# Routing tokens by one-hot matmuls and row gathers, and splitting one expert's weights on two other engines

## The chip, the cores and the metric

The kernel runs on one core of a Trainium2 chip. Its five engines run their own instruction queues and meet at semaphores: TensorE (PE, with its weight loads as PEld), VectorE (DVE), ScalarE (ACT), GpSimd (POOL) and SyncE (SP), which here only issues DMAs. The metric is device time in microseconds (us) of one execution, lower is better; the time before is the median of three runs, 513.67 us.

## The reference, cut to what matters

Three stages run one after the other: a gated linear attention over 1536 tokens of 320 values, a dense feed-forward stage, and a mixture of eight experts of which each token uses one.

```python
h = x @ w_in                                   # 1536x320 @ 320x2048
g = h * np.tanh(softplus(h))
x = g @ w_out                                  # 2048 -> 320
logits = x @ w_gate
e_idx = np.argmax(logits, axis=1)
gate_w = softmax(logits)[arange, e_idx]
eom = sigmoid(x @ w_output_gate)
for e in range(8):
    mask = e_idx == e
    h = np.maximum(x[mask] @ w1[e], 0.0)       # 320 -> 1024
    out[mask] = gate_w[mask, None] * eom[mask, e, None] * (h @ w2[e])
```

## The kernel before, in words

**Precision.** Each fp32 operand of a large matmul is split into a high part (rounded to TensorE's fp32r format) and a low part (source minus high part), so that one product takes three matmuls (`three`, L1205 to L1207). Splitting a piece of weights is therefore two instructions: a rounding copy ("hi") and a subtraction ("lo"). An expert has six pieces of up to 128x1024 (three of w1, three of w2). SP loads them through two staging buffers (`stage`), and the load of a piece waits until the piece two before it has its lo part (`piece_lo`).

**Attention stage** (to about 100 us). SP loads tiles, and between them the weights of the feed-forward stage. At the end of its loads SP also writes 19 blocks of padding rows to the buffer `scattered` in HBM (L389).

**Feed-forward stage** (to about 300 us). Four groups of 384 tokens, 16 slices of the hidden dimension each. In the first group ACT and DVE also split expert 0's pieces (`first_hi`, L652, and `first_lo`, L919). ACT's first such copy waits for the load of that piece. At the end of each group POOL keeps the three result tiles (`x2_new`) in SBUF (`keep_x2`, L492). After its last clamp POOL splits pieces 0 to 2 of expert 1 (L439 hi, L441 lo), while the last slices are still going through ACT, DVE and PE.

**Routing** (300 to 333 us). DVE finds each token's expert, PE counts ranks with matmuls, DVE turns that into a destination row `pos`, and POOL scatters the 12 tiles of tokens, with scale and token number as two more columns, to `scattered` (L518). Rows of one expert are contiguous there and padded to blocks of 128. Meanwhile ACT and DVE split pieces 3 to 5 of expert 1 and 0 to 2 of expert 2 (`HELPED`, L687 and L1022).

**Expert stage** (333 us to the end). There are 19 blocks of 128 rows (`BLOCKS`). The inputs of the reference give the eight experts 2, 2, 3, 3, 1, 2, 2 and 2 blocks, and the two spare ones are computed with expert 7's weights, so block 15 is expert 7's first. For each block b, ACT loads the rows (L691), PE transposes them (`turn_rows`), multiplies by w1 (`expert_hidden`), transposes the hidden rows (`turn_hidden`) and multiplies by w2 (`expert_back`). Weights have three slots. `expert_hidden(b)` waits until all six pieces of the block's expert are split. POOL splits the rest of expert 2 (pieces 3 to 5), then experts 3 to 7 one after the other, each half as soon as its slot is free (the `marker` instruction L535 is the first of each half), and only then scatters the 19 output blocks to `out` (L543).

Of the kernel before, what the change touches and what calls it, by code (L numbers as in the profile page):

```python
# [53 lines left out]
ROW = DM + 2  # L54
# [4 lines left out]
CONSTS = 13  # L59
# [14 lines left out]
HELP_2 = 3  # L74
START_WARM = (2, 5, 6, 4)
WARM_EXPERTS = (6, 4)

def build_program(nc, qT, kT, k_tok, v_tok, i_gate, f_gate, o_gate, w_in, w_out, w_gates, w1, w2, out):
# [13 lines left out]
    wts = at("wts", [P, SLOTS * SLOT], F32R, 0)  # L92
    W_IN_HI, W_IN_LO = SLOT, SLOT + NKC * FF
# [27 lines left out]
    x2 = at("x2", [P, GTILES, TOKENS], F32, XT0)  # L121

    y_all = at("y_all", [P, BLOCKS, DM], F32, XT0)
    o = XT0 + 4 * BLOCKS * DM
    xs = at("xs", [P, ROW], F32, o); o += 4 * ROW + 24
# [41 lines left out]
    ones_b = small("ones_b", [P, P], BF16)  # L167
    x2T = small("x2T", [P, NKC * P], F32)
# [9 lines left out]
    tok_i = small("tok_i", [P, TILES], I32)  # L178
    ones8 = small("ones8", [P, EXPERTS], F32)
    row_scale = small("row_scale", [P, BLOCKS], F32)  # L180
    row_tok = small("row_tok", [P, BLOCKS], U32)
    blk_i = small("blk_i", [1, BLOCKS], I32)
# [5 lines left out]
    pad_rows = small("pad_rows", [P, ROW], F32)  # L188
# [4 lines left out]
    def routing(name, shape, dtype):  # L193
        t = small(name, shape, dtype)
        assert o <= R0 + 4 * GTOK * 12
        return t
# [15 lines left out]
    top, top_score, den_e, z_sel, ez, s_den, scale_t, pos_f = col  # L212


    scattered = nc.dram_tensor("scattered", (BLOCKS * P, ROW), F32, kind="Internal").ap()

    with ExitStack() as ctx:
# [8 lines left out]
        RANK_PS, COUNT_PS = 0, 1  # L226
# [8 lines left out]
        pads_out, pad_built = sem("pads_out"), sem("pad_built")  # L235
# [21 lines left out]
        x2_act, x2_dve, x2_kept = sem("x2_act"), sem("x2_dve"), sem("x2_kept")  # L257
        x2_turned, x2T_done, logits_made, logits_done = sem("x2_turned"), sem("x2T_done"), sem("logits_made"), sem("logits_done")
        route, shifted_done, exps_done, z_done, ez_done = sem("route"), sem("shifted_done"), sem("exps_done"), sem("z_done"), sem("ez_done")
        mask_done, ranked, pos_done, tables_done, tok_written = sem("mask_done"), sem("ranked"), sem("pos_done"), sem("tables_done"), sem("tok_written")  # L260
        rows_out, rows_in = sem("rows_out"), sem("rows_in")
        xb_turned, xb_hi, xb_lo, row_kept = sem("xb_turned"), sem("xb_hi"), sem("xb_lo"), sem("row_kept")
# [28 lines left out]
        def piece_number(e, j):  # L291
            return MISH_PIECES + e * PIECES_PER_EXPERT + j
# [110 lines left out]
        def _(pool):  # L403
# [108 lines left out]
            pool.wait_ge(pads_out, 16 * BLOCKS)  # L512
            pool.wait_ge(pos_done, 1)
            pool.wait_ge(tok_written, 2)
            pool.wait_ge(x2_kept, GROUPS)
# [6 lines left out]
            n_split += len(HELPED)  # L522
            pool.wait_ge(piece_lo, n_split)
            for j in range(HELP_2, PIECES_PER_EXPERT):
                expert_piece(2, j)
# [14 lines left out]
            for b in range(BLOCKS):  # L540
                pool.wait_ge(ey_done, b + 1)
                pool.wait_ge(row_kept, 2 * b + 2)
# [8 lines left out]
        def _(act):  # L551
# [117 lines left out]
            keep_acc(GROUPS - 1)  # L669
            for i in range(GTILES):  # L670
# [10 lines left out]
            act.wait_ge(y_made, GROUPS * FCH)  # L681
# [46 lines left out]
            with act.Fori(1, BLOCKS - 2) as b:  # L728
                act_block(b)
# [692 lines left out]
```

## Time and profile before

| What | Value |
|---|---|
| median of three runs | 513.67 us (512.80 to 515.52) |
| profiled execution, its own time | 512.53 us |
| its span, first to last instruction | 510.8 us |
| busy share of the span | PE 88%, PEld 80%, DVE 58%, ACT 45%, POOL 44% |
| mean granted TensorE clock | 0.957 of full speed |
| share of the chain that ended last | PE 80%, DVE 5%, DMA 4%, POOL 3% |

The span is 1.7 us shorter than the profiled execution's own time; the median of the runs is 1.1 us above that time. The busy shares are means over three stages with different limits, so they do not say what a change in one stage is worth.

### The profile page before, as it was taken

What the parts mean: (1) busy time and instruction counts of PE and PEld (TensorE: products, weight loads), DVE (VectorE), ACT (ScalarE), POOL (GpSimd) and SP (SyncE); (2) the same over time, 40 slices, a digit from 0 to 9 for tenths busy, and PEclk for the clock granted to TensorE, in tenths of its full rate; (3) what the DMA queues carried; (4) which work ended last, traced back from release to release, by engine and by line L of the source; (5) the groups of instructions that cost most, each with busy time, mean ns of one, the idle gap of its engine ahead of it and who ended that gap; (6) DMA issues with size and microseconds to landing.
All of it is one profiled execution on the core that took longest, in us unless ns stands there. A gap on an engine that the chain in (4) does not pass through costs nothing.

```text
span 510.8 us, 9823 instructions
## 1 busy us (share of the span) xinstructions
PE 451.0 (88%) x2926; PEld 410.8 (80%) x2927; DVE 295.6 (58%) x669; ACT 229.8 (45%) x502; POOL 226.6 (44%) x236
## 2 busy tenths in 40 slices
PE   2999999969999999999999770089999999999993
PEld 1588888959998998999899760048989898989893
DVE  4477787689986677667766836223343434343431
ACT  3655554188876567557666522222232323232310
POOL 2354454122122112111211554755978888978601
PEclk9999999989999999999999975589999999999998
DMA  8566666912120000000000024862454455543200
GB/s 237 158 185 158 190 185 182 252 44 57 51 80 3 0 1 1 0 0 0 0 0 0 8 71 132 251 182 61 136 165 137 129 171 131 152 139 96 89 9 0
DMA packets 39721, 49.08 MB, mean 96 GB/s; under 512 B 16012, under 2 KB 32784, under 8 KB 39696
## 3 DMA queue, kind: packets, MB, share of 16 engines
q1 hardware_dynamic: 34932, 39.68, 28.5%
q10 hardware_dynamic: 3276, 5.15, 3.6%
q0 software_dynamic: 1488, 3.95, 2.1%
q8 instruction: 12, 0.20, 0.2%
q14 instruction: 13, 0.11, 0.1%
HBM read 41.59 MB, written 8.22 MB: 98 GB/s over the span
## 4 chain that ended last, share of the span: by engine, by line
PE 80%; DVE 5%; DMA 4%; issue 3%; POOL 3%; SPq 2%; ACT 1%; DVEq 0%; POOLq 0%; ACTq 0%
PE ps L1205 18%; PE ps L1207 17%; PE ps L1206 17%; PE ps L1146 3%; PE ps L1359 3%; POOL scattered L518 3%; PE ps L1086 3%; PE ps L1112 2%; PE ps L1221 2%; PE ps L1219 2%; PE ps L1153 2%; PE ps L1334 2%; PE ps L1332 2%; SPq L389 2%; PE ps L1246 2%
## 5 line engine op out<-in xcount | busy, mean ns | idle before, releaser
L441 POOL TENSOR_TENSOR wts<-stage,wts 128x1024 fp32r<-128x1024 f32 (+3 forms) x48 | 106.0, 2209 | 31.2 <-DVE xtile L851 28.2
L487 POOL TENSOR_SCALAR u_buf<-u_buf 128x384 f32<-128x384 f32 x64 | 33.9, 530 | 149.4 <-ACT u_buf L617 149.1
L1205 PE MATMUL ps<-wts,g_hi 128*128 128x320 f32 x192 | 61.3, 319 | 12.6 <-DVE g_lo L900 9.4
L883 DVE SCALAR_TENSOR_TENSOR n_buf<-u_buf 128x384 f32<-128x384 f32 x64 | 35.6, 556 | 45.1 <-POOL u_buf L487 45.1
L1207 PE MATMUL ps<-wts,g_lo 128*128 128x320 f32 x192 | 60.8, 317 | 0.0
L1206 PE MATMUL ps<-wts,g_hi 128*128 128x320 f32 x192 | 60.6, 315 | 0.0
L617 ACT ACTIVATE u_buf<-ps 128x384 f32<-128x384 f32 x64 | 31.3, 489 | 54.2 <-PE ps L1221 54.2
L1205 PE MATMUL ps<-wts,hT 128*128 x152 | 48.6, 319 | 1.7 <-DVE hT L1048 1.7
L1205 PEld LDWEIGHTS ps<-wts,g_hi 128*128 128x128 f32 x192 | 37.3, 194 | 14.4 <-DVE g_lo L900 10.4
L710 ACT ACTIVATE hT<-ps 128x512 fp32r<-128x512 f32 x38 | 20.7, 596 | 61.8 <-PE ps L1359 61.8
L1086 PE MATMUL ps<-mask_neg,ident_b 128*128 128x512 bf16 x59 | 22.1, 443 | 28.9 <-DMA scattered<-x,pos 24.6
L1207 PE MATMUL ps<-wts,hT 128*128 x152 | 47.0, 309 | 0.0
L1206 PE MATMUL ps<-wts,hT 128*128 x152 | 46.9, 309 | 0.0
L1205 PE MATMUL ps<-xT,wts 128*128 (+1 forms) x128 | 45.3, 354 | 0.0
L1206 PE MATMUL ps<-xT,wts 128*128 (+1 forms) x128 | 43.5, 340 | 0.0
L1207 PE MATMUL ps<-xT,wts 128*128 (+1 forms) x128 | 43.4, 339 | 0.0
L439 POOL TENSOR_SCALAR wts<-stage 128x1024 fp32r<-128x1024 f32 (+2 forms) x36 | 35.9, 998 | 14.3 <-DMA stage<-w 13.6
L1043 DVE COPY h_row<-ps 128x512 f32<-128x512 f32 x19 | 13.1, 691 | 45.5 <-PE ps L1334 45.5
L900 DVE TENSOR_TENSOR g_lo<-g_buf,g_hi 128x384 fp32r<-128x384 f32 x64 | 39.4, 618 | 0.0
L631 ACT ACTIVATE g_hi<-g_buf 128x384 fp32r<-128x384 f32 x64 | 33.6, 524 | 9.7 <-PE ps L1207 9.3
L1207 PEld LDWEIGHTS ps<-wts,g_lo 128*128 128x128 f32 x192 | 37.4, 195 | 0.0
L1206 PEld LDWEIGHTS ps<-wts,g_hi 128*128 128x128 f32 x192 | 37.3, 194 | 0.0
(204 smaller groups left out, 1119.5 us busy)
## 6 DMA issues: line engine op xcount, KB each, us to landing
stage<-w SPq DMA_DIRECT2D x16, 512.0 KB
stage<-w SPq DMA_DIRECT2D x16, 480.0 KB
stage<-w SPq DMA_DIRECT2D x16, 256.0 KB
scattered<-pad_rows SPq DMA_DIRECT2D x19, 161.0 KB, 4.6
xs<-scattered ACTq DMA_DIRECT2D x19, 161.0 KB, 2.3
stage<-w SPq DMA_DIRECT2D x8, 320.0 KB
stage<-w_out SPq DMA_DIRECT2D x5, 480.0 KB
stage<-w_in SPq DMA_DIRECT2D x4, 512.0 KB
```

Of the source, the lines that this page charges most:

```text
L439: pool.tensor_scalar(hi, src, 1.0, 0.0, ALU.mult, ALU.add).then_inc(piece_hi, 1)
L441: pool.tensor_tensor(lo[:], src[0:rows], hi[0:rows].bitcast(F32), ALU.subtract).then_inc(piece_lo, 1)
L487: pool.tensor_scalar(u_buf[b][:], u_buf[b][:], E20, 0.0, ALU.min, ALU.max).then_inc(c_done, 1)
L617: act.activation(u_buf[b][:], ps[:, H_PS + m % 4, 0:GTOK], ACT.Exp).then_inc(u_done, 1)
L631: act.activation(g_hi[b][:], g_buf[b][:], ACT.Copy).then_inc(hi_done, 1)
L710: act.activation(hT[:, 0, k * 512:(k + 1) * 512], ps[:, EHT_PS + k, :], ACT.Relu).then_inc(ht_hi, 1)
L883: dve.scalar_tensor_tensor(out=n_buf[b][:], in0=u_buf[b][:], scalar=2.0, in1=u_buf[b][:], op0=ALU.add, op1=ALU.mult).then_inc(n_done, 1)
L900: dve.tensor_tensor(g_lo[b][:], g_buf[b][:], g_hi[b][:].bitcast(F32), ALU.subtract).then_inc(lo_done, 1)
L1086: pe.matmul(ps[:, bank, :].rearrange("p (h t) -> p h t", t=P), ident_b[:], mask_neg[:].unsqueeze(1).to_broadcast([P, 4, P]), start=True, s ...
L1205: pe.matmul(out, lhs[0], rhs[0], start=first, stop=False)
L1206: pe.matmul(out, lhs[0], rhs[1], start=False, stop=False)
L1207: return pe.matmul(out, lhs[1], rhs[0], start=False, stop=last)
```

## The change

It replaces how tokens get to their experts' blocks, and who splits which weights.

- The padding writes and the 12 scatters are gone, and so are the two extra columns. The feed-forward results go to an HBM buffer `x2d` in token order (three stores from SP, the last two from ACT) instead of into SBUF by POOL.
- DVE builds one-hot tables from `pos` (row in the block, and block), and PE multiplies them (`by_rows`, two sums of 12 matmuls), which gives for each row of each block its token number (`src_tok`, `row_tok`) and, from a second sum, its scale (`row_scale`).
- POOL gathers the rows of each block from `x2d` straight into `y_all` (`load_rows`, 19 gathers), from where PE transposes them.
- Expert 1's weights are loaded raw, after the last feed-forward hidden matmul, into the half of its slot that later holds the lo parts. ACT makes all six hi parts, DVE all six lo parts in place (`split_raw`), after `x_lo(0)`. The second `expert_hidden` waits for all of them.
- POOL splits all six pieces of expert 2, between the gathers, and no weights before the routing.
- TensorE's loop over blocks is written out, and six warming matmuls in place of six and four stand ahead of the first block.

```diff
@@ SP, after the loads of the attention stage
-            sp.wait_ge(pad_built, 2)
-            for b in range(BLOCKS):
-                sp.dma_start(scattered[b * P:(b + 1) * P, :], pad_rows[:]).then_inc(pads_out, 16)
...
+            expert_loads(0, range(PIECES_PER_EXPERT))
+            expert_loads(RAW + 1, range(2))
+            for n in range(GROUPS - 1):
+                store_x2(n)
+            sp.wait_ge(h_made, GROUPS * FCH)
+            for j in range(PIECES_PER_EXPERT):
+                _, _, dst = raw_piece(j)
...
@@ POOL, after the clamps
-            pool.wait_ge(h_made, GROUPS * FCH)
-            expert_piece(1, 0)
-            expert_piece(1, 1)
-            keep_x2(GROUPS - 1)
-            expert_piece(1, 2)
...
-            for t in range(TILES):
-                n, i = t // GTILES, t % GTILES
-                pool.indirect_dma_start(
-                    out=scattered, out_offset=bass.IndirectOffsetOnAxis(ap=pos[:, t:t + 1], axis=0),
-                    in_=x2[:, i, n * GTOK:n * GTOK + ROW], in_offset=None).then_inc(rows_out, 16)
...
-            for j in range(HELP_2, PIECES_PER_EXPERT):
-                expert_piece(2, j)
+            def load_rows(b):
+                if b >= XS_SEMS:
+                    pool.wait_ge(rows_in[b % XS_SEMS], 16 * (b // XS_SEMS))
+                pool.indirect_dma_start(
+                    out=y_all[:, b, :], out_offset=None, in_=x2d,
+                    in_offset=bass.IndirectOffsetOnAxis(ap=src_tok[:, b:b + 1], axis=0)).then_inc(rows_in[b % XS_SEMS], 16)
+            pool.wait_ge(x2_out, 16 * (GROUPS + 1))
+            pool.wait_ge(src_ready, 1)
+            for b in range(4):
+                load_rows(b)
+            for j in range(3):
+                expert_piece(RAW + 1, j)
+            for b in range(4, 8):
+                load_rows(b)
+            for j in range(3, PIECES_PER_EXPERT):
+                expert_piece(RAW + 1, j)
+            for b in range(8, BLOCKS):
+                load_rows(b)
             pool.wait_ge(tables_done, 1)
@@ DVE, after pos
+            then(dve.tensor_tensor(at_blk[:, :, 0, :], iota_blk[:].unsqueeze(1).to_broadcast([P, TILES, BLOCKS]),
+                                   blk_of[:].unsqueeze(2).to_broadcast([P, TILES, BLOCKS]), ALU.is_equal))
...
+            dve.wait_ge(rows_found, 1)
+            then(dve.tensor_copy(tok_f[:], found[:, 2, :]))
...
+            row_scales()
             x_lo(0)
+            keep_scales()
+            for j in range(PIECES_PER_EXPERT):
+                split_raw(j)
             dve_block(0)
@@ PE, the expert stage
+            pe.wait_ge(scales_hot, 3)
+            by_rows(SCALE_PS, s_blk).then_inc(scales_found, 1)
             pe.wait_ge(tables_done, 1)
-            pe.wait_ge(rows_out, 16 * TILES)
-            keep_warm(EY_PS, WARM_EXPERTS[0])
+            keep_warm(EY_PS, WARM_EXPERTS)
             turn_rows(0)
-            keep_warm(EY_PS, WARM_EXPERTS[1])
             expert_hidden(0, weights_of(0), pieces_for(0))
             turn_rows(1)
             turn_hidden(0)
+            pe.wait_ge(raw_lo, PIECES_PER_EXPERT)
             expert_hidden(1, weights_of(1), pieces_for(1))
```

POOL's queue before, from the scatters to the first half of expert 3 (`stage` is a staging buffer, `x` the kept tokens; L439 is a hi part, L441 a lo part):

```order
L518 DMA scattered<-x_74,pos 2432x322 x12
L439 TENSOR_SCALAR wts<-stage_89 128x960
L441 TENSOR_TENSOR wts<-stage_89,wts 128x960
L439 TENSOR_SCALAR wts<-stage_88 128x960
L441 TENSOR_TENSOR wts<-stage_88,wts 128x960
L439 TENSOR_SCALAR wts<-stage_89 128x640
L441 TENSOR_TENSOR wts<-stage_89,wts 128x640
L531 TENSOR_LOAD ends_tab
L531 ISA x2
L534 REGISTER_ALU
L535 TENSOR_TENSOR marker<-ident 1x8
```

The same place now, behind the first four gathers and the first three pieces of expert 2 (L537 is a gather, L477 a hi part, L479 a lo part):

```order
L537 DMA y_all<-x2d,src_tok 128x320 x4
L477 TENSOR_SCALAR wts<-stage_88 128x960
L479 TENSOR_TENSOR wts<-stage_88,wts 128x960
L477 TENSOR_SCALAR wts<-stage_87 128x960
L479 TENSOR_TENSOR wts<-stage_87,wts 128x960
L477 TENSOR_SCALAR wts<-stage_88 128x640
L479 TENSOR_TENSOR wts<-stage_88,wts 128x640
L537 DMA y_all<-x2d,src_tok 128x320 x11
L559 TENSOR_LOAD ends_tab
L559 ISA x2
L562 REGISTER_ALU
L563 TENSOR_TENSOR marker<-ident 1x8
```

So 19 gathers and six pieces stand between `src_tok` and expert 3, where 12 scatters and three pieces stood between `pos` and expert 3.

DVE's queue now, between the routing tables and the first block's hidden rows (`col_154` is the scale of each token, `raw` expert 1's weights):

```order
L1059 TENSOR_TENSOR s_blk<-at_blk,s_part 128x12x19 [waits route]
L1059 TENSOR_TENSOR s_blk<-at_blk,s_part 128x12x19 x2
L1077 TENSOR_TENSOR xbT<-ps,xbT 128x256 [waits xb_hi]
L1080 TENSOR_TENSOR xbT<-ps,xbT 64x128
L1066 COPY s_sum<-ps 128x19 [waits scales_found]
L1067 TENSOR_TENSOR s_sum<-ps,s_sum 128x19 [waits route]
L1068 TENSOR_TENSOR row_scale<-ps,s_sum 128x19 [waits route]
L1073 TENSOR_TENSOR wts<-raw,wts 128x1024 [waits raw_hi,route]
L1073 TENSOR_TENSOR wts<-raw,wts 128x1024 [waits raw_hi] x2
L1073 TENSOR_TENSOR wts<-raw,wts 128x960 [waits raw_hi] x2
L1073 TENSOR_TENSOR wts<-raw,wts 128x640 [waits raw_hi]
L1087 COPY h_row<-ps 128x512 [waits eh_made]
```

The six subtractions moved from the time of the scatters to behind the first block's rows, ahead of the copy of its hidden rows.

## Rows read from the trace of the kernel before

**Rows 1.** Windows: length, PE, PEld, DVE, ACT, POOL busy, clock, DMA share, GB/s.

```profile
292.30:299.30 7.00, 5.62 (x20) 5.22 (x21) 4.27 (x3) 0.52 (x1) 3.38 (x2) 0.52 0.50 145
332.90:336.90 4.00, 4.00 (x11) 1.65 (x12) 0.21 (x2) 0.16 (x1) 3.36 (x3) 0.50 0.65 194
440.00:460.00 20.00, 20.00 (x118) 17.88 (x117) 7.65 (x18) 5.03 (x10) 16.68 (x11) 1.00 0.48 134
```

**Rows 2.** PE timeline, routing to second block: start, us, instruction, [idle before <-releaser].

```profile
307.74 0.50 PE L1309 MATMUL ps<-mask_b,ones_b 128*128 128x8 bf16 x12
332.89 2.72 PE L1086 MATMUL ps<-mask_neg,ident_b 128*128 128x512 bf16 x6 [24.65 <-DMA scattered<-x,pos]
...
338.15 0.49 PE L1205 MATMUL ps<-wts,xbT 128*128 x1 [0.40 <-DVE xbT L1036]
...
344.76 0.50 PE L1205 MATMUL ps<-wts,xbT 128*128 x1 [0.68 <-issue]
```

**Rows 3.** PE timeline, first matmul of block 15.

```profile
464.80 0.48 PE L1205 MATMUL ps<-wts,xbT 128*128 x1
```

**Rows 4.** POOL timeline, from the scatters to the first output block.

```profile
311.88 1.19 POOL L518 DMA_INDIRECT scattered<-x,pos  x1 [6.02 <-DVE pos L1000]
313.38 2.87 POOL L518 DMA_INDIRECT scattered<-x,pos  x1 [0.30 <-issue]
...
328.82 0.96 POOL L518 DMA_INDIRECT scattered<-x,pos  x1 [0.30 <-issue]
...
348.83 0.19 POOL L535 TENSOR_TENSOR marker<-ident 1x8 f32<-1x8 f32 x1 [8.48 <-PE ps L1334]
...
357.27 1.05 POOL L439 TENSOR_SCALAR wts<-stage 128x1024 fp32r<-128x1024 f32 x1 [1.11 <-DMA stage<-w]
...
361.61 0.19 POOL L535 TENSOR_TENSOR marker<-ident 1x8 f32<-1x8 f32 x1 [0.80 <-PE ps L1207]
...
370.84 0.19 POOL L535 TENSOR_TENSOR marker<-ident 1x8 f32<-1x8 f32 x1
...
417.53 0.19 POOL L535 TENSOR_TENSOR marker<-ident 1x8 f32<-1x8 f32 x1 [0.82 <-PE ps L1334]
...
462.81 1.01 POOL L543 DMA_INDIRECT out<-y_all,row_tok  x1 [0.15 <-issue]
```

**Rows 5.** Timeline of all engines, start of the feed-forward stage.

```profile
85.14 9.41 SPq L389 DMA_DIRECT2D scattered<-pad_rows  x19
...
100.44 0.29 DVE L799 TENSOR_TENSOR xT<-ps,xT 64x128 fp32r<-64x128 f32 x1
...
102.35 0.49 ACT L652 ACTIVATE wts<-stage 128x340 fp32r<-128x340 f32 x1 [2.39 <-DMA stage<-w]
```

**Rows 6.** Timeline of all engines, end of the feed-forward stage.

```profile
286.56 0.55 DVE L900 TENSOR_TENSOR g_lo<-g_buf,g_hi 128x384 fp32r<-128x384 f32 x1
...
289.31 2.52 POOL L441 TENSOR_TENSOR wts<-stage,wts 128x1024 fp32r<-128x1024 f32 x1
289.55 2.69 DVE L900 TENSOR_TENSOR g_lo<-g_buf,g_hi 128x384 fp32r<-128x384 f32 x1
...
292.30 0.42 PE L1205 MATMUL ps<-wts,g_hi 128*128 128x320 f32 x1 [3.06 <-DVE g_lo L900]
...
300.27 0.31 PE L1207 MATMUL ps<-wts,g_lo 128*128 128x320 f32 x1
```

**Rows 7.** DVE timeline, end of the routing.

```profile
310.77 0.17 DVE L1000 CAST pos<-col 128x12 uint32<-128x12 f32 x1
...
311.24 0.30 DVE L1004 TENSOR_TENSOR cmp<-ends,blk_f 1x152 f32<-1x152 f32 x1
...
313.12 0.17 DVE L1013 TENSOR_SCALAR need_tab<-e_of 1x19 int32<-1x19 f32 x1
313.20 2.21 DVE L1022 TENSOR_TENSOR wts<-stage,wts 128x960 fp32r<-128x960 f32 x2
```

**Rows 8.** Scatter line L518 by itself: time from issue to landing.

```profile
DMA to landing us min/median/max: 2.9/4.5/6.6
```

More of the change, by code:

```diff
@@ L53 @@
 SLOT = 2 * HALF
-ROW = DM + 2
 V1 = HD + 1
@@ L58 @@
 PAD_TOKEN = 4096.0
-CONSTS = 13
+CONSTS = 16
+RAW = 1
+XS_SEMS = 4
 NR = TILES * HEADS
@@ L92, in build_program @@
     wts = at("wts", [P, SLOTS * SLOT], F32R, 0)
+    raw = at("raw", [P, HALF], F32, 4 * (RAW * SLOT + HALF))
     W_IN_HI, W_IN_LO = SLOT, SLOT + NKC * FF
@@ L177, in build_program @@
     pos = small("pos", [P, TILES], U32)
-    tok_i = small("tok_i", [P, TILES], I32)
+    p_int = small("p_int", [P, 1], I32)
     ones8 = small("ones8", [P, EXPERTS], F32)
@@ L181, in build_program @@
     row_tok = small("row_tok", [P, BLOCKS], U32)
+    src_tok = small("src_tok", [P, BLOCKS], U32)
+    iota_row = small("iota_row", [P, P], I32)
+    iota_blk = small("iota_blk", [P, BLOCKS], I32)
+    iota_tile = small("iota_tile", [P, TILES], I32)
+    p_col = small("p_col", [P, 1], F32)
     blk_i = small("blk_i", [1, BLOCKS], I32)
@@ L212, in build_program @@
     top, top_score, den_e, z_sel, ez, s_den, scale_t, pos_f = col
-    scattered = nc.dram_tensor("scattered", (BLOCKS * P, ROW), F32, kind="Internal").ap()
+    row_i, blk_of = (routing(n, [P, TILES], I32) for n in ("row_i", "blk_of"))
+    s_rest = routing("s_rest", [P, TILES], F32)
+    s_part = routing("s_part", [P, 3, TILES], BF16)
+    at_row = routing("at_row", [P, TILES, P], BF16)
+    at_blk = routing("at_blk", [P, TILES, 3, BLOCKS], BF16)
+    s_blk = at("s_blk", [P, TILES, 3, BLOCKS], BF16, x2T_at)
+    tok_f = routing("tok_f", [P, BLOCKS], F32)
+    pad_f = routing("pad_f", [P, BLOCKS], F32)
+    s_sum = routing("s_sum", [P, BLOCKS], F32)
+    x2d = nc.dram_tensor("x2d", (TOKENS, DM), F32, kind="Internal").ap()
     with ExitStack() as ctx:
@@ L234, in build_program @@
         piece_in = [sem("piece_in0"), sem("piece_in1")]
-        pads_out, pad_built = sem("pads_out"), sem("pad_built")
+        raw_in = [sem(f"raw_in{j}") for j in range(PIECES_PER_EXPERT)]
+        raw_hi, raw_lo = sem("raw_hi"), sem("raw_lo")
         consts, prep, selx_built = sem("consts"), sem("prep"), sem("selx_built")
@@ L669, in _ @@
             keep_acc(GROUPS - 1)
+            last = (GROUPS - 1) * GTOK
+            act.wait_ge(x2_act, 2 * GROUPS)
+            act.dma_start(x2d[last:last + 2 * P, :].rearrange("(i p) n -> p i n", p=P), x2_new[:, 0:2, :]).then_inc(x2_out, 16)
+            act.wait_ge(x2_dve, GROUPS)
+            act.dma_start(x2d[last + 2 * P:TOKENS, :], x2_new[:, 2, :]).then_inc(x2_out, 16)
             for i in range(GTILES):
@@ L1065, in dve_block @@
                 hT_lo(b)
-            keep_row(0)
+            row_scales()
             x_lo(0)
+            keep_scales()
+            for j in range(PIECES_PER_EXPERT):
+                split_raw(j)
             dve_block(0)
@@ L1300, in _ @@
             pe.wait_ge(mask_done, 1)
+            for t in range(TILES):
+                mm = pe.matmul(ps[:, COUNT_PS, 0:EXPERTS], ones_b[:], mask_b[:, t, :], start=(t == 0), stop=(t == TILES - 1))
+            mm.then_inc(counted, 1)
             for t in range(TILES - 1):
@@ L1306, in _, with by_rows @@
             pe.matmul(ps[:, RANK_PS, 0:NTE], tri_b[:], mask_b[:].rearrange("p t e -> p (t e)"), start=False,
-                      stop=True, skip_group_check=True)
-            for t in range(TILES):
-                mm = pe.matmul(ps[:, COUNT_PS, 0:EXPERTS], ones_b[:], mask_b[:, t, :], start=(t == 0), stop=(t == TILES - 1))
-            mm.then_inc(ranked, 1)
+                      stop=True, skip_group_check=True).then_inc(ranked, 1)
+            def by_rows(bank, blocks):
+                for t in range(TILES):
+                    if bank == TOK_PS and t % (TILES // 2) == 0:
+                        pe.wait_ge(rows_hot, 3 + t // (TILES // 2))
+                    mm = pe.matmul(ps[:, bank, 0:3 * BLOCKS], at_row[:, t, :], blocks[:, t].rearrange("p k b -> p (k b)"),
+                                   start=(t == 0), stop=(t == TILES - 1))
+                return mm
+            by_rows(TOK_PS, at_blk).then_inc(rows_found, 1)
             def weights_of(b):
```

181 lines of the change are left out of this document (95 added, 86 removed).

## The prediction

> **What bounds the kernel now.** I read the timeline of TensorE first. It stands still for 24.65 us, until the last scatter lands [rows 2]; this is the gap that the change is aimed at. Then I asked what follows the gap. In a window of the expert stage PE is busy 20.00 of 20 us and POOL 16.68 [rows 1]: PE bounds that stage, but POOL is not far behind, and I followed its timeline to the end. POOL starts expert 3 at 348.83, after 8.48 us in which it waited for PE to free the slot, and ends expert 7 at 462.66 (462.81 less 0.15) [rows 4]. PE's first block of expert 7, block 15, starts at 464.80 [rows 3]. So the work on weights that POOL does in a row has 2.1 us to spare at its end. Whatever makes POOL start expert 3 later than 348.83 by more than that, less the waits inside, is paid at the end of the kernel, however early PE starts.
>
> I number the steps on the old time axis.
>
> **1. Padding writes gone.** SP issues them from 85.14 for 9.41 us, and expert 0's first piece is queued behind them; ACT waits for that piece 2.39 us, to 102.35. Without it ACT would wait for DVE's `xT_lo`, which ends at 100.73 [rows 5]. Gain 1.6 us (not over 2.4, the whole wait).
>
> **2. POOL splits nothing at the end of the feed-forward stage.** DVE's subtraction L900 usually takes 0.55 us; beside POOL's L441 (289.31 to 291.83) it takes 2.69, and PE waits 3.06 us for it, then runs at a granted clock of 0.52, the lower of its two levels (1.2 GHz), for 7 us [rows 1, 6]. PE was free at 289.24. With L900 at 0.55 its result is there at 290.1, and the 27 matmuls left, at 0.147 each (half of what they take at the low level), end at 294.1 where they ended at 300.58 [rows 6]. Gain 6.5 us.
>
> **3. From `pos` to the first gather.** `pos` is done at 310.94 [rows 7], less 8.1 from steps 1 and 2: 302.8. New on DVE are three small steps (0.17 each as L1013 [rows 7], 0.2 with the hand-over, my estimate), three tables of 228 columns and two of 768. A DVE instruction of 152 columns took 0.30, and 960 columns took 1.1 (2.21 for two) [rows 7], so I take 0.38 and 0.96. Then the last six of PE's matmuls (12 small ones took 0.50 [rows 2]; I take 0.4 for six of 57 columns), and three small steps to `src_tok`. Sum 0.6 + 1.1 + 1.9 + 0.4 + 0.6 = 4.6, so 307.4. From `pos` to POOL's first scatter passed 0.94 [rows 4, 7]; the first gather starts at 308.4. The stores to `x2d` begin near 295 and have 13 us, so they are hidden; if they were late, POOL's wait would grow by as much. The raw loads start with the last hidden matmul and have 20 us before anyone needs them.
>
> **4. POOL from there to expert 3.** No gather is in the trace. The nearest rows are the scatters, 0.96 plus 0.30 between two [rows 4], and I take 1.26; the bounds are half of that and the 1.65 that four landings in flight would give at the slowest landing, 6.6 us [rows 8]. Nineteen gathers: 23.9. Six pieces: from one marker to the next an expert took 22.0, of which 1.1 and 0.8 were waits and two times 0.28 the markers [rows 4], so 19.5. The third piece waits for its load, as at 357.27: 1.1. The marker: 0.3. So 308.4 + 44.8 = 353.2.
>
> To this comes what POOL loses to DVE. The subtractions `split_raw` start when `x_lo(0)` and the scales are done: `src_tok` 307.4, tables and scale tables about 5, PE's second sum and six warming matmuls 0.7 + 2.7 [rows 2], and 2.5 from there to the first block's matmuls (335.61 to 338.15 before [rows 2]), so near 318.8, when POOL is in expert 2's second piece. Three of the six fall between POOL's instructions on pieces, some of it in the wait for a load; I charge 2.5. The other three run while POOL is at gathers. There the row speaks: the scatter at 313.38 took 2.87 and not 0.96, beside DVE's two subtractions of 2.21 from 313.20 [rows 4, 7]; it seems to wait for their end. I charge another 2.5. Together 5.0; the bounds are 0 and 7.7 (six subtractions of 1.1 and three scale tables of 0.38, each held against POOL in full).
>
> The Trainium skill, page "SBUF — State Buffer", section "Who interferes with whom", states that a DVE instruction with two SBUF inputs and a GpSimd instruction that reads SBUF shut each other out for a whole instruction, and, marked as inferred, that a tensor_tensor does not hold up descriptor generation. By that the second 2.5 would be nothing, and the time 2.5 us lower. The scatter of 2.87 [rows 4] speaks against it, and the sum goes by the row.
>
> Expert 3 then starts at 358.2 on POOL, 9.4 later than before.
>
> **5. From expert 3 to the end.** From 348.83 to 462.66 POOL took 113.8, in which it waited 0.80 and 0.82 for PE [rows 4]. A POOL that is late does not wait for PE: 112.2. Expert 7 is ready at 470.4, and block 15 starts there and not at 464.80: +5.6 us. POOL takes 22.4 for an expert, PE 17.1 for two blocks (8.57 each from block 1 to block 15 [rows 2, 3]), so PE waits ahead of experts 5, 6 and 7, some 3 to 5 us each. After waits of 3.06 and 24.65 us its clock was at 0.50 to 0.52 for 4 to 7 us [rows 1, 2, 6], so the restart costs half of 4 us, 2.0 (bounds 0 and 3.4). Only the last restart counts, since the others lie ahead of a wait. What follows block 15 is unchanged. Written out or as a loop, PE's stream showed no gap inside a block in the steady part [rows 1], so I charge nothing for the unrolling; PE's waits would hide up to 3 us of it, except behind block 15. What ACT and DVE save (19 row loads, 38 small copies) lay in their idle time.
>
> PE itself starts earlier: hidden(0) at 318.3 and not 338.15. But the second block needs all six subtractions (to about 330), then the copy of the hidden rows, and starts near 333 and not 344.76 [rows 2], with a low clock again. That gain, about 10 us, is what PE loses again waiting for POOL.
>
> **Sum.** 512.53 for the profiled execution + 5.6 + 2.0 = 520.1. The median of the runs is 1.1 above that execution, so I forecast **521.3 us**, 1.5% slower. A change under 0.5% (2.6 us) counts as none, about what a measurement of this kernel can tell from no change. With locks and clock at nothing the same sum gives 514.3; with 7.7 and 3.4 it gives 525.4.
>
> **Rivals.**
>
> *POOL is not late, faster.* Place: the 19 gathers ahead of expert 3. For it: no row shows a gather, and the 0.30 between two scatters is not work. Against: descriptors for 128 rows have to be made either way, and the scatters to `out` cost the same as those to `scattered` (1.01 the first [rows 4]). The point where it decides: 0.40 us less for each gather makes up the 7.6. At half the cost, 0.63, expert 7 is ready 12 us earlier, and the median is 509.3. PE's own floor, with about 10 us gained at block 1, is near 504.
>
> *The locks cost nothing, no change.* For it: POOL has waits for loads that the subtractions may fall into. Against: the 2.87 and the 2.69 [rows 4, 6]. 514.3 us.
>
> *Gathers wait for landings, slower still.* Each gather from the fifth on waits for the one four before it. For it: landings of up to 6.6 us [rows 8], with weight loads on the same DMA engines. Against: the median is 4.5, under four times 1.26. Eleven gathers in a row at 1.65 cost 4.3 more: 525.6.
>
> **Chances and range.** The forecast 0.57, POOL not late 0.23, no change 0.13, landings 0.07. This gives faster 0.23, same 0.13, slower 0.64. The range reaches from half of the first rival's cases, 508, to 528, above the upper bound of the sum and the third rival. The likeliest case alone spans 514.3 to 525.4.
>
> **What the profile would show.** Right: no row of PE waiting for L900 at the end of the feed-forward stage, and that stage ends about 8 us earlier; first gather near 308; the first block's matmuls near 318, then a wait of several us for DVE; expert 3's first marker on POOL near 358 with no wait ahead of it; and PE waiting ahead of blocks 11, 13 and 15 for POOL's L479, the last near 470. Wrong: gathers under 0.9 us apart, or a marker that waits for PE. If PE waits nowhere after block 1, POOL was not the bound and the forecast fails in step 4. If the waits are there but the end is early, step 5's sum is.

## The result, and the profile after

The changed kernel takes 518.39 us (median of 20 runs, 515.11 to 521.92), the kernel before 514.51 (20 runs, 511.93 to 519.70). The ratio is 1.0068, with a 95% interval of 1.0044 to 1.0092: slower by 0.7%, or 3.5 us (the two medians differ by 3.9). The profiled execution took 521.03 us, its span 519.2.

TensorE's timeline in that execution, from the attention stage to the last block (columns as in [rows 2]):

```profile
18.94 2.77 PE L1131 MATMUL ps<-mask_neg,ident_b 128*128 128x512 bf16 x6
...
29.36 1.16 PE L1157 MATMUL ps<-qT_sb,kT_sb 40*128 40x128 f32 x16
...
111.59 0.41 PE L1250 MATMUL ps<-wts,g_hi 128*128 128x320 f32 x1 [3.40 <-DVE g_lo L917]
...
293.01 0.42 PE L1250 MATMUL ps<-wts,g_hi 128*128 128x320 f32 x1 [0.66 <-DVE g_lo L917]
298.29 0.44 PE L1198 MATMUL ps<-ident,x_new 128*128 128x128 f32 x2 [0.86 <-ACT x_new L666]
...
322.68 0.50 PE L1250 MATMUL ps<-wts,xbT 128*128 x1 [1.45 <-DVE xbT L1080]
335.29 1.94 PE L1415 MATMUL ps<-ident,h_row 128*128 128x128 f32 x8 [8.26 <-DVE h_row L1087]
336.96 0.79 PE L1250 MATMUL ps<-wts,xbT 128*128 x1
...
426.13 0.57 PE L1250 MATMUL ps<-wts,xbT 128*128 x1 [2.04 <-POOL wts L479]
448.27 0.50 PE L1250 MATMUL ps<-wts,xbT 128*128 x1 [3.32 <-POOL wts L479]
470.91 0.79 PE L1250 MATMUL ps<-wts,xbT 128*128 x1 [5.36 <-POOL wts L479]
```

The wait of 3.06 us for L900 [rows 6] has become one of 0.66, and the gap of 24.65 ahead of the warming matmuls [rows 2] is gone. In its place stand waits of 5.14 and 5.72 for DVE's tables ahead of the warming matmuls, 8.26 us ahead of block 1, and three waits for POOL's L479, ahead of blocks 11, 13 and 15, each longer than the last. POOL's timeline shows why:

```profile
313.37 1.20 POOL L537 DMA_INDIRECT y_all<-x2d,src_tok  x1 [22.54 <-DVE row_tok L1035]
314.87 0.96 POOL L537 DMA_INDIRECT y_all<-x2d,src_tok  x1 [0.30 <-issue]
...
326.54 1.92 POOL L477 TENSOR_SCALAR wts<-stage 128x1024 fp32r<-128x1024 f32 x1 [1.21 <-DMA stage<-w]
328.54 3.18 POOL L479 TENSOR_TENSOR wts<-stage,wts 128x1024 fp32r<-128x1024 f32 x1
331.88 1.73 POOL L537 DMA_INDIRECT y_all<-x2d,src_tok  x1 [0.15 <-issue]
...
359.55 0.95 POOL L537 DMA_INDIRECT y_all<-x2d,src_tok  x1 [0.31 <-issue]
360.52 0.19 POOL L563 TENSOR_TENSOR marker<-ident 1x8 f32<-1x8 f32 x1
...
469.13 1.53 POOL L479 TENSOR_TENSOR wts<-stage,wts 128x640 fp32r<-128x640 f32 x1
```

The marker of expert 3 came after 8.48 us of waiting for TensorE [rows 4]; now it stands right behind the last gather, and from the first gather to expert 7's last subtraction POOL waits for nobody but loads. In the chain that ended last the shares have moved with it (before: PE 80%, POOL 3%):

```profile
PE 59%; POOL 20%; DMA 10%; DVE 5%; issue 4%; ACT 1%; SPq 1%; DVEq 0%; POOLq 0%
```

The two profiled spans differ by 8.4 us, the runs by 3.5. The first two rows above hold 4.6 of that: the second set of 16 score matmuls starts at 29.36 here, at 24.78 in the execution of before, in code that is the same. The six matmuls at 18.94 took 2.77 us, 1.46 before. TensorE's rows of before:

```profile
18.14 1.46 PE L1086 MATMUL ps<-mask_neg,ident_b 128*128 128x512 bf16 x6
...
24.78 1.16 PE L1112 MATMUL ps<-qT_sb,kT_sb 40*128 40x128 f32 x16
...
108.59 0.64 PE L1205 MATMUL ps<-wts,g_hi 128*128 128x320 f32 x1 [4.96 <-DVE g_lo L900]
...
301.43 0.44 PE L1153 MATMUL ps<-ident,x_new 128*128 128x128 f32 x2 [0.86 <-ACT x_new L639]
```

So I split each profiled execution at the first transposes behind the feed-forward stage (ident,x_new: 298.29 here, 301.43 before) and call the rest of the span the tail: 519.2 - 298.29 = 220.9 after, 510.8 - 301.43 = 209.4 before. From the second score matmuls to that split it is 268.9 us after, 276.7 before. The change gains 7.7 us there and loses 11.5 in the tail, 3.8 in all, and that is near the 3.5 of the runs.

### The profile page after: what moved, and what is told of

It is laid out like the page before. It is cut to its first block, busy times and chain, and to the rows that moved or that the text cites. A ratio compares the mean times of both kernels' runs of the same rounds, so it can differ in the third digit from the quotient of the medians.

```text
span 519.2 us, 9527 instructions
## 1 busy us (share of the span) xinstructions
PE 458.6 (88%) x2946; PEld 415.3 (80%) x2946; DVE 298.7 (58%) x653; ACT 229.1 (44%) x502; POOL 229.4 (44%) x240
## 4 chain that ended last, share of the span: by engine, by line
PE 59%; POOL 20%; DMA 10%; DVE 5%; issue 4%; ACT 1%; SPq 1%; DVEq 0%; POOLq 0%
PE ps L1250 12%; PE ps L1252 11%; PE ps L1251 11%; POOL wts L479 10%; DMA stage<-w 9%; POOL wts L477 5%; PE ps L1191 4%; POOL y_all L537 4%; PE ps L1131 3%; PE ps L1157 2%; PE ps L1264 2%; PE ps L1266 2%; PE ps L1141 2%; PE ps L1291 2%; PE ps L1143 2%
## 5 line engine op out<-in xcount | busy, mean ns | idle before, releaser
L479 POOL TENSOR_TENSOR wts<-stage,wts 128x1024 fp32r<-128x1024 f32 (+3 forms) x48 | 106.3, 2215 | 32.9 <-DVE xtile L868 29.9
L525 POOL TENSOR_SCALAR u_buf<-u_buf 128x384 f32<-128x384 f32 x64 | 35.0, 547 | 157.7 <-ACT u_buf L644 157.7
L1250 PE MATMUL ps<-wts,g_hi 128*128 128x320 f32 x192 | 59.8, 312 | 7.2 <-DVE g_lo L917 4.1
L900 DVE SCALAR_TENSOR_TENSOR n_buf<-u_buf 128x384 f32<-128x384 f32 x64 | 35.6, 556 | 43.8 <-POOL u_buf L525 43.8
L1252 PE MATMUL ps<-wts,g_lo 128*128 128x320 f32 x192 | 59.6, 311 | 0.0
L1251 PE MATMUL ps<-wts,g_hi 128*128 128x320 f32 x192 | 59.2, 308 | 0.0
L1250 PE MATMUL ps<-wts,xbT 128*128 x76 | 33.2, 437 | 12.2 <-POOL wts L479 10.7
L1250 PEld LDWEIGHTS ps<-wts,g_hi 128*128 128x128 f32 x192 | 36.2, 189 | 8.9 <-DVE g_lo L917 4.8
L477 POOL TENSOR_SCALAR wts<-stage 128x1024 fp32r<-128x1024 f32 (+2 forms) x36 | 36.1, 1002 | 12.2 <-DMA stage<-w 11.5
L1098 DVE TENSOR_SCALAR y_all<-ps,row_scale 128x320 f32 (+1 forms) x19 | 10.5, 551 | 46.2 <-PE ps L1252 46.2
L905 DVE TENSOR_TENSOR q_buf<-ps,n_buf 128x384 f32<-128x384 f32 x64 | 35.7, 557 | 2.2
L917 DVE TENSOR_TENSOR g_lo<-g_buf,g_hi 128x384 fp32r<-128x384 f32 x64 | 35.3, 552 | 2.6 <-ACT g_hi L658 2.6
L1251 PEld LDWEIGHTS ps<-wts,g_hi 128*128 128x128 f32 x192 | 36.2, 188 | 0.0
```

Of the source, the lines that this page charges most:

```text
L477: pool.tensor_scalar(hi, src, 1.0, 0.0, ALU.mult, ALU.add).then_inc(piece_hi, 1)
L479: pool.tensor_tensor(lo[:], src[0:rows], hi[0:rows].bitcast(F32), ALU.subtract).then_inc(piece_lo, 1)
L525: pool.tensor_scalar(u_buf[b][:], u_buf[b][:], E20, 0.0, ALU.min, ALU.max).then_inc(c_done, 1)
L900: dve.scalar_tensor_tensor(out=n_buf[b][:], in0=u_buf[b][:], scalar=2.0, in1=u_buf[b][:], op0=ALU.add, op1=ALU.mult).then_inc(n_done, 1)
L905: dve.tensor_tensor(q_buf[b][:], ps[:, H_PS + m % 4, 0:GTOK], n_buf[b][:], ALU.mult).then_inc(q_done, 1)
L917: dve.tensor_tensor(g_lo[b][:], g_buf[b][:], g_hi[b][:].bitcast(F32), ALU.subtract).then_inc(lo_done, 1)
```

## The experiments

Theory A is that of the prediction: what POOL does in a row sets the end. Theory B: TensorE's own stream sets it. Each kernel was timed in five rounds against the kernel before; tails are of its one profiled execution.

| kernel | ratio to before, 95% interval | tail, us |
|---|---|---|
| before | 1 | 209.4 |
| after | 1.0068 (1.0044 to 1.0092) | 220.9 |
| e1 POOL held | 1.0213 (1.0164 to 1.0262) | 229.5 |
| e2 no subtractions | 1.0010 (0.9966 to 1.0054) | 217.2 |
| e3 two pieces early | 0.9923 (0.9887 to 0.9958) | 214.3 |
| e4 three gathers late | 1.0001 (0.9964 to 1.0039) | 218.0 |
| e5 gathers spread | 0.9809 (0.9776 to 0.9842) | 208.7 |
| e6 e3 and e5 | 0.9721 (0.9682 to 0.9760) | 204.4 |
| e7 before, split later | 0.9961 (0.9927 to 0.9995) | 216.7 |
| e8 before, POOL held | 1.0038 (1.0012 to 1.0064) | 215.9 |
| e9 e6, no subtractions | 0.9698 (0.9650 to 0.9746) | 200.6 |
| e10 e6, other order | 0.9801 (0.9749 to 0.9853) | 209.5 |

**e1, POOL held ahead of expert 3.**

```diff
+            pool.wait_ge(scales_found, 1)
+            for k in range(14):
+                pool.tensor_scalar(logits[:], logits[:], E20, 0.0, ALU.min, ALU.max).then_inc(idled, 1)
+                pool.wait_ge(idled, k + 1)
             pool.wait_ge(tables_done, 1)
```

> The changed kernel with 14 small instructions more on POOL, on a tile that nobody needs any more, between the last gather and expert 3: some 5 us (14 of 192 columns, each about 0.28 by the clamp of 384 columns at 0.547, plus the hand-over). Theory A (what POOL does in a row sets the end): expert 7 is ready later by all of it, block 15 too, and the time grows by the added length, to 1.017 of before. Theory B (TensorE's own stream sets the end, by the wait at block 1 and the low clock behind each wait; what stands on POOL is only waited for because TensorE is early there): the wait at block 15 grows but less is lost elsewhere, under 2 us, to at most 1.011.

The instructions took 5.92 us, and with the hand-over the marker came 7.0 later behind the first gather than in the changed kernel. The time grew by 1.0213 - 1.0068, 7.5 us: all of it, which is above the 5 that I had meant to put in. POOL's timeline (the 1.00 ahead of the marker is put down to TensorE, whose products for expert 0 were long done):

```profile
357.87 5.92 POOL L557 TENSOR_SCALAR logits<-logits 128x192 f32<-128x192 f32 x14
364.80 0.19 POOL L568 TENSOR_TENSOR marker<-ident 1x8 f32<-1x8 f32 x1 [1.00 <-PE ps L1395]
```

**e2, DVE's subtractions for expert 1 left out.**

```diff
-                dve.tensor_tensor(lo, src, hi.bitcast(F32), ALU.subtract).then_inc(raw_lo, 1)
+                dve.memset(lo.bitcast(F32), 0.0).then_inc(raw_lo, 1)
```

> The changed kernel with DVE's six subtractions for the second expert left out: zeros are written in place of the low part, so expert 1 is computed without its low part. DVE then holds nothing against POOL and is free earlier. Theory A: block 1 starts some 5 to 8 us earlier, but the end moves only by what POOL lost to the subtractions: POOL's L477, L479 and two gathers beside them took 0.87, 0.78, 0.77 and 0.5 longer than the others, 2.9 in all, so the end comes 2 to 3 us earlier, 1.001 to 1.003 of before, and the waits ahead of blocks 11, 13 and 15 grow. Theory B: the end comes earlier by the 5 to 8 us of block 1, 0.991 to 0.997.

The wait ahead of block 1 fell from 8.26 to 2.83 us, yet the time fell by 3.0 only (interval 0.9966 to 1.0054, so the runs alone don't part this from the changed kernel; the tail is 3.7 shorter). POOL's row tells where it begins: from the first gather to the marker 352.42 - 308.38 = 44.0 us, 47.2 in the changed kernel. Of the tail's 3.7, 2.1 stand ahead of block 15 and 1.6 behind it, for a reason that e2 was not made for: behind the wait at block 15 TensorE's granted clock stayed at 1.00 here (section on the prediction, step 5). TensorE, which starts block 1 earlier, waits longer at block 11:

```profile
324.85 1.11 PE L1415 MATMUL ps<-ident,h_row 128*128 128x128 f32 x8 [2.83 <-DVE h_row L1087]
...
418.72 0.79 PE L1250 MATMUL ps<-wts,xbT 128*128 x1 [4.20 <-POOL wts L479]
441.94 0.79 PE L1250 MATMUL ps<-wts,xbT 128*128 x1 [3.20 <-POOL wts L479]
463.83 0.49 PE L1250 MATMUL ps<-wts,xbT 128*128 x1 [3.13 <-POOL wts L479]
```

**e3, two pieces of expert 2 split while POOL waits for the routing.**

```diff
-            pool.wait_ge(x2_out, 16 * (GROUPS + 1))
-            pool.wait_ge(src_ready, 1)
-            for b in range(4):
-                load_rows(b)
             pool.wait_ge(piece_lo, n_split)
-            for j in range(3):
+            pool.wait_ge(y_made, GROUPS * FCH)
+            for j in range(2):
                 expert_piece(RAW + 1, j)
+            pool.wait_ge(x2_out, 16 * (GROUPS + 1))
+            pool.wait_ge(src_ready, 1)
+            for b in range(4):
+                load_rows(b)
+            expert_piece(RAW + 1, 2)
```

> The changed kernel with the first two pieces of expert 2 split by POOL before the routing, in the 22.5 us in which it waits for the tokens' numbers, instead of behind the first four gathers. Theory A: two pieces, 0.95 + 2.2 each, leave the chain, -6.3 us; the two subtractions of POOL hold up DVE's small routing steps, +1 to +3 at the first gather (bound 4.4); so the end comes 3 to 5 us earlier, 0.997 to 1.001 of before, and the wait ahead of block 15 shrinks. Theory B: routing is later and with it block 0; the end comes 1 to 3 us later, 1.009 to 1.013.

0.9923: 7.5 us faster than the changed kernel, more than expected, and faster than before. POOL's pieces held up one small DVE step only, for 1.25 us:

```profile
300.85 1.51 DVE L982 TENSOR_TENSOR shifted<-logits,col 128x96 f32<-128x96 f32 x1
302.40 0.26 DVE L985 SCALAR_TENSOR_TENSOR score<-shifted,prefer 128x96 f32<-128x96 f32 x1
```

From the split to expert 3's marker POOL needs 351.00 - 296.04 = 55.0 us, 62.2 in the changed kernel. Of these 7.3 us 5.1 arrive at block 15, and the clock behind its wait stayed at 1.00 here too, which gives 1.6 more.

**e4, three gathers behind expert 7.**

```diff
-            for b in range(8, BLOCKS):
+            for b in range(8, BLOCKS - 3):
                 load_rows(b)
...
                     for j in pieces:
                         expert_piece(e, j)
+            for b in range(BLOCKS - 3, BLOCKS):
+                load_rows(b)
```

> The changed kernel with the gathers of blocks 16 to 18 moved behind expert 7's last piece. Theory A: POOL starts expert 3 three gathers earlier (3 x 1.25 = 3.75 us), expert 7 is ready 3.75 earlier, the wait of 5.36 ahead of block 15 falls to about 1.6; gather 16 lands 1.25 + 3.4 behind expert 7's last piece, when TensorE is just through the hidden products of block 15 (5.3 us with the low clock), so nothing is lost there: 3.75 to 5 us earlier, 0.997 to 1.000 of before. Rival: the wait for gather 16's landing takes back 1 to 2 us, 1.001 to 1.003. Theory B: no difference, 1.007.

3.4 us faster than the changed kernel, and no row of TensorE waits for a landing: theory A, at the edge of its figure.

**e5, the last eleven gathers spread into POOL's waits for loads.**

```diff
-            for b in range(8, BLOCKS):
-                load_rows(b)
+            n_rows = 8
...
                     for j in pieces:
+                        if j in (0, 2):
+                            load_rows(n_rows)
+                            n_rows += 1
                         expert_piece(e, j)
+            load_rows(n_rows)
```

> The changed kernel with the gathers of blocks 8 to 18 taken out from between expert 2 and expert 3; one stands instead ahead of the first and of the third piece of each later expert, where POOL waits for a load (11.5 us in 12 waits), and one behind expert 7. Theory A: POOL is at expert 3 some 13.5 us earlier, each gather of 1.25 lies mostly in a wait of 0.85 to 1.3, and TensorE waits for no weights behind block 1; so its waits of 2.0, 3.3 and 5.4 ahead of blocks 11, 13 and 15 and the low clock behind them (some 2 us) go: 10 to 12.7 us earlier than the changed kernel, 0.983 to 0.988 of before. Rival: the gathers are not hidden in the waits (the load is late because POOL frees the buffer late, so a gather moves the whole sequence on): POOL gains nothing over the whole and expert 7 is ready about 1.25 earlier, for the one gather behind it: 1.003 to 1.005.

0.9809, 13.3 us faster than the changed kernel, a little better than theory A's figure and far from the rival's. From expert 3's marker to expert 7's last subtraction POOL took 113.2 us with ten gathers of 1.0 in it, where the changed kernel took 110.1 without them: 3.1 us more, where ten gathers in a block take 12.5 (0.95 and 0.30 each). The waits for loads have nearly gone; this is the list of POOL's waits in that stretch, first of the changed kernel, then of e5 (total, times, longest):

```profile
POOL wts L477 <- DMA stage<-w: 10.3, 11, 1.2
```

```profile
POOL wts L477 <- DMA stage<-w: 0.6, 1, 0.6
```

One wait of TensorE for weights is left, 2.80 us ahead of block 15.

**e6, e3 and e5 together.** Its edit is the two above.

> The edit of e5 and that of e3 (two pieces of expert 2 before the routing) together. Theory A: with e5 POOL no longer bounds, so e3's edit, worth 4 to 7 us by itself, is worth nothing here; the routing is 1.25 us later but DVE's subtractions for expert 1 meet POOL less, and block 1 started 0.4 us earlier against the end of the feed-forward stage in e3: the same as e5 within 1.5 us, 0.982 to 0.988. If e5's rival holds (gathers not hidden), this one is at e3's time less 1.25: 0.988 to 0.991.

0.9721, the fastest but for e9, 14 us under the kernel before. My figure missed: since e5 still had a wait for POOL at block 15, e3's edit had something left to give. Of the 4.3 by which the tail is shorter than e5's, 3.0 are that wait, and the other 1.2 lie at block 1 (it starts 0.45 earlier behind the split, and takes 9.06 and not 9.85). In e6 TensorE waits nowhere for weights behind block 1. e4, e5 and e6 lean on the tokens at hand: ahead of expert e POOL waits until the blocks of expert e - 3 are through, and with another spread of tokens over the experts one of those could be a block whose gather stands behind that wait. e3 doesn't need this.

**e7, the kernel before with step 2 alone.**

```diff
-            pool.wait_ge(h_made, GROUPS * FCH)
             pool.wait_ge(piece_lo, n_split)
+            keep_x2(GROUPS - 1)
             expert_piece(1, 0)
             expert_piece(1, 1)
-            keep_x2(GROUPS - 1)
             expert_piece(1, 2)
```

> The kernel before with step 2 of the change alone: POOL's three pieces of expert 1 stand behind its last copy for the scatter and no longer beside the last products of the feed-forward stage. By my step 2 that stage ends 6.5 us earlier; POOL's pieces (10.5 us) then run beside the routing and hold up one or two small DVE steps (1.25 in e3, up to 2.5); TensorE bounds what follows, and POOL's chain moves with it: 4 to 5 us earlier, 0.990 to 0.993 of before. Rival: the last piece ends too late and holds up the scatters, or the subtractions of POOL hold up more of the routing: 0 to 2 us, 0.996 to 1.000.

The rival's figure: 2.0 us faster. The feed-forward stage did end 6.5 earlier (276.7 from the second score matmuls to the split, 270.1 here), but DVE's routing paid most of it back. DVE's timeline beside the three pieces; these steps take 0.17 to 0.26 undisturbed:

```profile
299.48 1.02 DVE L962 TENSOR_TENSOR shifted<-logits,col 128x96 f32<-128x96 f32 x1
300.54 2.40 DVE L965 SCALAR_TENSOR_TENSOR score<-shifted,prefer 128x96 f32<-128x96 f32 x1
...
304.44 0.71 DVE L979 TENSOR_SCALAR col<-col 128x12 f32<-128x12 f32 x1 [0.18 <-DVE col L974]
...
305.65 1.95 DVE L983 COPY x<-col 128x12 f32<-128x12 f32 x1
...
309.45 0.17 DVE L999 CAST pos<-col 128x12 uint32<-128x12 f32 x1
```

From the split to `pos` it is 14.6 us (309.45 - 294.90), 9.3 before (310.77 - 301.43). Another 2.1 went between `pos` and block 1, so that this one execution has a span of 511.6, 0.8 longer than that of before; the 2.0 gained is what the runs say.

**e8, the kernel before with POOL held at expert 3.**

```diff
                     pool.wait_ge(slot_free, n_free)
+                    if n_free == 1:
+                        for k in range(14):
+                            pool.tensor_scalar(logits[:], logits[:], E20, 0.0, ALU.min, ALU.max).then_inc(idled, 1)
+                            pool.wait_ge(idled, k + 1)
```

> The kernel before with POOL held for 5.9 us (the 14 small instructions of e1, as they measured there) at the start of expert 3, behind its wait for TensorE. By my step 5 POOL had 2.1 us to spare at the end, and the waits for TensorE inside of 0.80 and 0.82 take up 1.6: expert 7 is ready 4.3 later, block 15 starts 2.2 later, and the low clock behind that wait costs up to 2: 2 to 4 us later, 1.004 to 1.008 of before. If POOL had no slack: 5.9 to 7.9 us, 1.011 to 1.015. If it were off the path: 1.000.

1.0038: 2.0 us of the 5.9 come out at the end (0.6 to 3.3 by the interval), the lower edge of what I expected of a slack of 2.1. Block 15 now waits for POOL, which it did not before [rows 3]; from expert 3's marker to block 15 it is 118.6 us, 116.0 before. The profiled execution is the longest of the twelve: of the 6.5 us that its tail is longer, 2.3 lie ahead of the hold (TensorE's wait for the last scatter is 26.95, 24.65 before), 2.6 in this stretch and 1.6 behind it. TensorE's row is:

```profile
470.14 0.49 PE L1210 MATMUL ps<-wts,xbT 128*128 x1 [2.41 <-POOL wts L442]
```

**e9, e6 without DVE's subtractions.** The edit is that of e2.

> e6 with DVE's six subtractions for expert 1 left out, as in e2 (zeros in place of the low part, so expert 1 is computed without it). With e6 TensorE no longer waits for weights behind block 1, so if theory A holds in full, the bound has gone over from POOL to TensorE's start: the wait of 4.67 ahead of block 1 goes for the most part and, other than in e2, comes out at the end: 3 to 5 us earlier than e6, 0.963 to 0.967 of before. If POOL still bounds somewhere behind block 1: 1 to 2 us, as its loss to the subtractions, 0.968 to 0.970.

By the times, 0.9698 beside 0.9721, undecided. By the profiled executions the tail is 3.7 us shorter than e6's, and TensorE again waits nowhere for weights behind block 1. So the bound has gone over to TensorE's start in this trace; the runs don't confirm the size.

**e10, e6 with block 0's copy between the subtractions.**

```diff
             for j in range(PIECES_PER_EXPERT):
+                if j == 3:
+                    keep_h(0)
                 split_raw(j)
-            dve_block(0)
+            dve_block(0, kept=True)
```

> e6 with DVE's copy of block 0's hidden rows placed between the third and the fourth of the six subtractions. TensorE turns the hidden rows (1.94) while the last subtractions run, and block 1 starts with the last of them, near 330.1 on e6's axis and not at 331.76: if TensorE's start is the bound, 1 to 2 us earlier than e6, 0.968 to 0.970 of before; otherwise the same as e6, 0.972.

A miss, slower than e6 by some 4 us. The six subtractions took 9.17 us in e6; here three took 3.50 and, set in beside POOL's L477 and L479, the other three 7.66. The low part of block 1's tokens stands behind them on DVE, so TensorE waits 8.02. DVE's timeline and then POOL's:

```profile
320.26 3.50 DVE L1078 TENSOR_TENSOR wts<-raw,wts 128x1024 fp32r<-128x1024 f32 x3
325.26 0.69 DVE L1092 COPY h_row<-ps 128x512 f32<-128x512 f32 x1 [1.50 <-PE ps L1398]
325.87 7.66 DVE L1078 TENSOR_TENSOR wts<-raw,wts 128x960 fp32r<-128x960 f32 x3
```

```profile
325.69 2.22 POOL L479 TENSOR_TENSOR wts<-stage,wts 128x960 fp32r<-128x960 f32 x1
327.87 1.90 POOL L477 TENSOR_SCALAR wts<-stage 128x960 fp32r<-128x960 f32 x1
```

## Why the prediction was right

The mechanism held: POOL comes late to expert 3, and TensorE pays for it at block 15. The sum of +7.6 us was too large by 4, since 3.5 to 3.8 were measured. Counted from the split, block 15 was forecast at 177.1 us (470.4 - 293.3) and started at 172.6; 2.6 of the difference lie in step 4 and 2.1 in step 5, of which part may be chance. That the profiled execution came out near the forecast, 521.03 beside 521.3, is the slow start of that execution and no merit of the sum.

Steps 1 and 2: 8.1 us forecast, 7.7 measured to the split. The stage's first wait for DVE fell from 4.96 to 3.40, and L900's at its end from 3.06 to 0.66. Step 2 alone, in e7, gave its 6.5 there.

Step 3: 4.6 us from `pos` to `src_tok`, and 4.6 measured (307.90 to 312.47). From the split to the first gather it is 15.1, as forecast. The tables' sizes were off both ways, 0.40 and 0.29 for 228 columns, 0.9 for 768:

```profile
307.73 0.17 DVE L1012 CAST pos<-col 128x12 uint32<-128x12 f32 x1
...
308.54 0.40 DVE L1017 TENSOR_TENSOR at_blk<-iota_blk,blk_of 128x228 bf16<-128x228 int32 x1
...
309.48 1.81 DVE L1025 TENSOR_TENSOR at_row<-iota_row,row_i 128x768 bf16<-128x768 int32 x2
...
312.29 0.18 DVE L1033 CAST src_tok<-tok_f 128x19 uint32<-128x19 f32 x1
...
323.21 11.33 DVE L1073 TENSOR_TENSOR wts<-raw,wts 128x1024 fp32r<-128x1024 f32 x6
```

Step 4: a gather is 0.95 us and 0.30 to the next, as I took from the scatters. So the rival "POOL is not late" falls, and "gathers wait for landings" too: from the second gather of a batch on no pitch is longer, but beside DVE's subtractions, and landings took 2.9 to 4.3. From the first gather to the marker I forecast 49.8, measured were 47.2. The mis-sized term is the locks: 5.0 forecast, 3.1 measured as the difference to e2; gathers and pieces alone took 44.0 there, 44.8 forecast. The rival that they cost nothing falls by the same number. (Its price of 514.3 put the restart at nothing as well; with the locks alone at nothing my sum gives 516.3.) In the row on which I set the 2.5 beside the gathers the trace agrees in kind: two gathers took 1.73 and 1.45 us beside the subtractions, and the same two 1.00 and 0.95 in e2. The loss is 0.78 + 0.50 and not 2.5. The Trainium skill, "SBUF — State Buffer", "Who interferes with whom", infers that a tensor_tensor does not hold up descriptor generation, so that nothing would be lost there; as in [rows 4], the measurement decides against that inference.

Step 5: 112.2 us from expert 3's marker to expert 7 ready, 110.1 measured. 1.7 of the 2.1 are shorter waits for loads, 10.3 us in this stretch, 12.0 before. Why they are shorter isn't shown. It is not that POOL is late, since e1, where it is later still, has 12.5 in the same stretch; e2, e3 and e4 have 11.3, 12.4 and 11.4, so the changed kernel's profiled execution has the lowest of them.

From block 15 to the end it is 48.3 us, 46.0 before. That these 2.3 are so near the 2.0 forecast for the restart is luck, for they are made up otherwise. From block 15's first matmul to that of block 16 it is 10.05 us, where a block that follows no wait takes 8.49 (e6; 8.55 in the loop before, so the written-out stream is no dearer): the restart cost 1.6. And from the end of the last matmul to the end of the span it is 7.5 us, 6.5 before, where step 5 had no change; why isn't shown. In the windows of the changed kernel behind the waits of 2.04, 3.32 and 5.36 us, the granted clock is 0.57, 1.00 and 0.59, against two levels of 0.5 (1.2 GHz) and 1.0 (2.4 GHz):

```profile
426.10:430.10 4.00, 3.97 (x11) 3.17 (x11) 0.00 (x0) 0.38 (x1) 2.85 (x2) 0.57 0.42 150
448.20:452.20 4.00, 3.93 (x18) 3.22 (x19) 0.00 (x0) 0.60 (x1) 2.99 (x2) 1.00 0.40 141
470.90:474.90 4.00, 3.99 (x11) 3.18 (x12) 0.00 (x0) 0.34 (x1) 3.08 (x4) 0.59 0.18 66
474.90:480.00 5.10, 5.10 (x34) 4.80 (x33) 1.41 (x3) 0.74 (x2) 3.88 (x5) 1.00 0.34 123
```

So a wait did not always bring the lower level, and the longer wait not more surely: behind waits of 3.13, 3.24 and 2.80 us at block 15 in e2, e3 and e5 the clock stayed at 1.00 and block 15 took 8.5, behind one of 2.85 in e4 it was 0.63 and block 15 took 9.90. The restart is 0 or about 1.5 us in these traces, and step 5 had it at 2.0, with 0 only as a bound.

TensorE's early start was sized well too (block 1 began 38.7 us behind the split, 43.3 before, so some 12 us earlier with steps 1 and 2), and it was lost as forecast, in waits of 2.0, 3.3 and 5.4. e1 to e6 show that it is POOL's sequence that takes it: what holds POOL up comes out at the end, and what frees POOL does too, until e6. Counted from the split, expert 3's marker came 7.0 later in e1 and 3.1, 7.3 and 3.8 earlier in e2 to e4, and block 15 8.9 later and 2.1, 5.1 and 2.7 earlier; the differences of 1.0 to 2.2 are, within 0.3 us, those of the waits for loads above.

## What to carry to other kernels

Where one engine has a long sequence that others only touch now and then, compare its end and not its busy share: 2.1 us of slack at the end decided here over a gap of 24.65 at the front. New work on such an engine costs little where it stands in the engine's own waits (e5: ten gathers cost 3.1 us, since 9.7 of 10.3 us of waits for loads went) and its full length where it stands in a block by itself. A two-input subtraction on POOL was paid on DVE in each place that was tried, in the feed-forward stage or in the routing (e7), and it was cheapest where DVE waited for somebody else (e3).

## What the runs showed of the hardware

The start of the attention stage varies between executions of the same code. The second set of 16 score matmuls began at 24.36 to 29.36 us in nine profiles of the changed kernel and its variants, while in three of the kernel before and its variants it was 24.78 to 24.94. In e6 it was 24.55, and the six matmuls that took 2.77 us in the changed kernel took 1.46:

```profile
17.91 1.46 PE L1136 MATMUL ps<-mask_neg,ident_b 128*128 128x512 bf16 x6
```

2.7 us is what six such matmuls take where the granted clock is at its lower level (2.72 at 332.89 in [rows 1, 2]), but over 14 to 26 us the profile's granted clock reads 1.00 in the changed kernel, in e6 and in the kernel before. TensorE had stood still for about 4 us some 8 us earlier in both executions (4.01 and 4.35, for the first `qT`). What decides it was not tried. Nor is it settled whether the changed kernel starts later on the whole: its nine profiles average 26.2, the three of before 24.8, and up to 1.4 of the 3.5 us between the runs could lie there. A single profiled span can therefore mislead by 5 us here, and a stage should be compared from a row inside it.

The six subtractions of expert 1 took 11.33, 9.17 and 3.50 + 7.66 us in three kernels, by what POOL did beside them, and POOL's instructions lengthened in the same places (L477 1.92 and not 1.04, L479 3.18 and not 2.35). A lock of this kind has no fixed price; it is read from the rows where two instructions overlap.

For POOL's scatters these rows say more than the prediction took from them. In the kernel before three scatters began while a subtraction of DVE was running, and each ended 0.84 us behind the end of that subtraction: 316.25 behind 315.41 [rows 4, 7], 323.34 behind 322.50, and 327.25 behind 326.41. Three that were under way when a subtraction began, at 318.08, 325.19 and 329.09, took their 0.96. The second of the three, from the timelines of DVE and POOL:

```profile
321.28 1.22 DVE L1022 TENSOR_TENSOR wts<-stage,wts 128x1024 fp32r<-128x1024 f32 x1 [2.37 <-ACT wts L687]
321.62 1.72 POOL L518 DMA_INDIRECT scattered<-x,pos  x1 [0.30 <-issue]
```

In the changed kernel the gather at 333.92 ended at 335.37, 0.83 behind the last subtraction. What these lost was the rest of the subtraction in which they began (for the first scatter, of two in a row): 1.9, 0.8 and 0.1 us, and 0.5 for the gather.
